# Block means of the last three head pairs: from GpSimd additions over loaded blocks to strips and a sum on TensorE

## What was changed

Pairs 5 to 7 now go the way of pairs 0 to 4. Their strips are summed on TensorE in feed-forward steps 1, 3 and 6, and the strips are added in steps 2, 4 and 7, each in PSUM bank 6, between `hidden` and `project`. GpSimd spreads the means in steps 2, 4 and 7. The block loads, GpSimd's additions and the transfers of the means are gone, with their buffers and semaphores. The core of the diff:

```diff
+    SUMS_C0 = {1: 5, 3: 6, 6: 7}
+    GATHER_C0 = {2: 5, 4: 6, 7: 7}
@@ sync (the DMA queue)
-            load_blocks(2)
             load_v(5)
...
                 if s == 2:
                     load_qk(7)
-                    place_means(5)
-                    load_blocks(3)
-                if s == 5:
-                    place_means(6)
-                    place_means(7)
@@ gpsimd, feed-forward step s
-                if s in (0, 3):
-                    steps = block_means(2 + s // 3, s // 3, steps)
+                if s in GATHER_C0:
+
+                    pool.wait_ge(w_lo, s + 3)
+                    put_means(GATHER_C0[s])
+                    pool.wait_ge(mean_put, GATHER_C0[s] + 1)
@@ tensor
-            def sum_blocks(i, m):
+            def sum_blocks(i, bank):
 
                 pe.wait_ge(v_in[i % 4], 128 * (i // 4 + 1))
                 pe.wait_ge(consts, SEL_DONE)
-                pe.wait_ge(q_kept, 4)
-                if m >= LAG_P:
-                    pe.wait_ge(p_kept, m - LAG_P + 1)
                 if i >= 1:
                     pe.wait_ge(mean_kept, i)
                 for a in range(GROUPS):
                     for quarter in range(4):
                         j = 4 * a + quarter
-                        mm = pe.matmul(banks[4][32 * quarter:32 * quarter + 32, 0:2 * DH],
+                        mm = pe.matmul(bank[32 * quarter:32 * quarter + 32, 0:2 * DH],
                                        blk[0:WCOLS, NBLK - 2 * j:NBLK - 2 * j + 32], vwin[0:WCOLS, i % 4, j, :, 0:DH],
                                        start=a == 0, stop=a == GROUPS - 1)
                 mm.then_inc(mean_summed, 1)
...
+                if m in SUMS_AT or m in GATHER_AT:
+                    pe.wait_ge(q_kept, 4)
+                    if m >= LAG_P:
+                        pe.wait_ge(p_kept, min(m - LAG_P + 1, LEAD))
@@ values
-                    if i < 5:
-                        pe.wait_ge(mean_put, i + 1)
-                    else:
-                        pe.wait_ge(mean_in[i % 4], 32)
+                    pe.wait_ge(mean_put, i + 1)
@@ tensor, feed-forward step s
                 hidden(s, 1)
                 if s >= 1:
+                    if s in SUMS_C0 or s in GATHER_C0:
+                        pe.wait_ge(attn_out, LEAD + s)
+                    if s in SUMS_C0:
+                        sum_blocks(SUMS_C0[s], banks[6])
+                    if s in GATHER_C0:
+                        gather_means(GATHER_C0[s], banks[6])
                     project(s - 1, 0)
                 if n is not None:
+                    pe.wait_ge(sums_kept, done_before(SUMS_C0, s + 1) + len(SUMS_AT))
+                    pe.wait_ge(mean_kept, done_before(GATHER_C0, s + 1) + len(GATHER_AT))
                     turn_p(n)
@@ vector, feed-forward step s
                 if 1 <= s <= N_GROUPS - LEAD:
                     normalise(LEAD + s - 1)
+                if s in SUMS_C0:
+                    keep_sums(SUMS_C0[s], banks[6])
+                if s in GATHER_C0:
+                    keep_means(GATHER_C0[s], banks[6])
                 hidden_low(s)
```

More of the change, by code:

```diff
@@ L91, in longformer_block @@
     probT = at("probT", [P, 2, GROUP, P], F32, o); o += 4096
-    vmean = at("vmean", [4 * NBLK, 2, DH], F32, o); o += 512
     blk = at("blk", [P, NBLK + 32], F32, o); o += (NBLK + 32) * 4
@@ L114, in longformer_block @@
     hs = at("hs", [P, 2, 2, TOK], F32R, XT + 65536)
-    vblk = at("vblk", [4 * NBLK, BLOCK, DH], F32, XT + 24576)
     qk_nat = [at("qk_nat0", [P, 2, ST, 2, DH], F32, 26112), at("qk_nat1", [P, 2, ST, 2, DH], F32, 26112 + 6144),
@@ L142, in longformer_block @@
     v_in = [sem(f"v_in{i}") for i in range(4)]
-    mean_in = [sem(f"mean_in{i}") for i in range(4)]
-    vblk_in = sem("vblk_in")
     theta_in, g_in, ch_in = sem("theta_in"), sem("g_in"), sem("ch_in")
@@ L152, in longformer_block @@
     consts = sem("consts")
-    vsum_step, vmean_done = sem("vsum_step"), sem("vmean_done")
     mean_summed, sums_kept, mean_gathered = sem("mean_summed"), sem("sums_kept"), sem("mean_gathered")
@@ L185, in longformer_block @@
     k_rows = k.rearrange("b h (t p) d -> p t (b h) d", p=P)
-    v_blocks = v.rearrange("b h (n r) d -> (b h n) (r d)", r=BLOCK)
     w1_v = w_ch1.rearrange("(k p) f -> p k f", p=P)
@@ L273, in _ @@
         def _(sp):
[L274 to L280, removed]
             def load_qk(i):
@@ L312, in load_w @@
                 sp.dma_start(w_raw[:, slot, 1], w_ch2[bass.ds(f * P, P), :]).then_inc(w_in[slot], 16)
[L314 to L322, removed]
             load_qk(0)
@@ L459, in put_means @@
                                  mean_lead[WCOLS:SCOLS, i % 2].unsqueeze(1).broadcast_to([NBLK, QT, 2, DH])).then_inc(mean_put, 1)
[L461 to L472, removed]
             def w_low(m, r):
@@ L510, in _ @@
             ln_power(0)
-            steps = 0
             for s in range(STEPS):
@@ L778, in sum_blocks, with gather_means @@
                 mm.then_inc(mean_summed, 1)
-            def gather_means(i, m):
+            def gather_means(i, bank):
                 pe.wait_ge(sums_kept, i + 1)
-                pe.wait_ge(p_kept, min(m - LAG_P + 1, LEAD))
-                pe.matmul(banks[4][WCOLS:P, 0:2 * DH], sel[:, :], mean_sums[:, :],
+                pe.matmul(bank[WCOLS:P, 0:2 * DH], sel[:, :], mean_sums[:, :],
                           start=True, stop=True).then_inc(mean_gathered, 1)
@@ L864, in lead @@
                     turn_qk(m)
+                if m in SUMS_AT or m in GATHER_AT:
+                    pe.wait_ge(q_kept, 4)
+                    if m >= LAG_P:
+                        pe.wait_ge(p_kept, min(m - LAG_P + 1, LEAD))
                 if m in SUMS_AT:
-                    sum_blocks(SUMS_AT[m], m)
+                    sum_blocks(SUMS_AT[m], banks[4])
                 if m in GATHER_AT:
-                    gather_means(GATHER_AT[m], m)
+                    gather_means(GATHER_AT[m], banks[4])
                 if LAG_V <= m:
@@ L1183, in ln_centre, with keep_sums @@
                                          op0=ALU.subtract, op1=ALU.mult).then_inc(ln_centred, 1)
-            def keep_sums(i):
+            def keep_sums(i, bank):
                 dve.wait_ge(mean_summed, i + 1)
@@ L1189, in keep_sums, with keep_means @@
                     dve.wait_ge(mean_gathered, i)
-                dve.tensor_copy(mean_sums[:, :], banks[4][:, 0:2 * DH]).then_inc(sums_kept, 1)
-            def keep_means(i):
+                dve.tensor_copy(mean_sums[:, :], bank[:, 0:2 * DH]).then_inc(sums_kept, 1)
+            def keep_means(i, bank):
                 dve.wait_ge(mean_gathered, i + 1)
@@ L1197, in keep_means @@
                 dve.tensor_copy(mean_lead[WCOLS:WCOLS + NBLK, i % 2].rearrange("p h d -> p (h d)"),
-                                banks[4][WCOLS:WCOLS + NBLK, 0:2 * DH]).then_inc(mean_kept, 1)
+                                bank[WCOLS:WCOLS + NBLK, 0:2 * DH]).then_inc(mean_kept, 1)
             def ln_tile(n):
@@ L1242, in lead @@
                 if m in SUMS_AT:
-                    keep_sums(SUMS_AT[m])
+                    keep_sums(SUMS_AT[m], banks[4])
                 if m in GATHER_AT:
-                    keep_means(GATHER_AT[m])
+                    keep_means(GATHER_AT[m], banks[4])
                 if m < LEAD and m % GROUPS == GROUPS - 1:
```

## What the kernel has to compute

```python
block, window = (32, 16)
k_sum = k.reshape(B, H, nb, block, D).max(axis=3)
v_sum = v.reshape(B, H, nb, block, D).mean(axis=3)      # the block means of this change
scores_l = where(|i - j| < window, scale * q @ k.T, -1e9)
scores_s = scale * q @ k_sum.T + log(block)
a = softmax([scores_l, scores_s])
x = a @ concatenate([v, v_sum], axis=2)                  # heads side by side: (B, S, 512)
x = x + relu(layer_norm(x) @ w_ch1) @ w_ch2              # feed-forward, width 2048
theta = x @ w_theta
u = x + w_tok_r @ (x * cos(theta)) + w_tok_i @ (x * sin(theta))
out = u + relu(u @ w_ch)
```

## The kernel as it stood

| | |
|---|---|
| median of three runs | 550.27 us |
| the profiled execution's own time | 550.09 us |
| its span on the profile | 548.2 us |
| TensorE busy | 524.7 us (96%) |
| VectorE, ScalarE, GpSimd busy | 216.0, 200.9, 211.8 us |
| granted TensorE clock, mean | 0.994 |
| chain that ended last | TensorE 90%, VectorE 4%, ScalarE 3% |

### Profiler output for the unedited kernel

The page is one execution under the profiler, slowest core; times in us unless marked ns, Lnnn a source line. Parts: engine busy times, 40 slices in busy tenths (PEclk is TensorE's granted clock), DMA queues, the critical chain, the costliest instruction groups (busy, mean ns, idle before and its releaser), DMA issues.

```text
span 548.2 us, 9181 instructions
## 1 busy us (share of the span) xinstructions
PE 524.7 (96%) x3586; PEld 431.5 (79%) x3586; DVE 216.0 (39%) x563; ACT 200.9 (37%) x411; POOL 211.8 (39%) x186
## 2 busy tenths in 40 slices
PE   3888789999999999999999999999999999999998
PEld 2667668887888788888887888888888888888886
DVE  3676934334443334333333313223444443712212
ACT  1665455445534326344434424251433231500000
POOL 3111663734235738393846566451511102000000
PEclk9998899999999999999999999999999999999999
DMA  9989955322224232222333322312444416634511
GB/s 181 176 167 230 199 121 146 85 67 66 79 98 133 77 117 77 78 78 77 108 117 127 111 78 77 115 39 77 173 173 172 161 56 247 267 135 150 198 74 39
DMA packets 84083, 67.76 MB, mean 124 GB/s; under 512 B 47880, under 2 KB 72712, under 8 KB 82312
## 3 DMA queue, kind: packets, MB, share of 16 engines
q1 hardware_dynamic: 83240, 64.55, 41.1%
q0 software_dynamic: 800, 2.62, 1.2%
HBM read 54.13 MB, written 12.58 MB: 122 GB/s over the span
## 4 chain that ended last, share of the span: by engine, by line
PE 90%; DVE 4%; ACT 3%; issue 1%; DMA 1%; SPq 0%; ACTq 0%; DVEq 0%
PE bank L732 77%; PE bank L738 4%; PE bank L808 3%; PE bank L849 2%; ACT prob L567 1%; PE bank L825 1%; DVE x L1276 1%; PE bank L756 1%; PE bank L760 1%; DVE low L1137 1%; DMA qk_nat<-in_q 1%; PE bank L775 1%; DVE xT L1211 0%; ACT probT L575 0%; DVE kT L1124 0%
## 5 line engine op out<-in xcount | busy, mean ns | idle before, releaser
L732 PE MATMUL bank<-xT,w1s 128*128 128x512 f32 (+1 forms) x588 | 144.0, 390 | 0.0
L732 PE MATMUL bank<-w2s,hs 128*128 128x512 f32 x576 | 142.7, 393 | 0.5 <-DVE hs L1282 0.5
L732 PEld LDWEIGHTS bank<-w2s,hs 128*128 128x128 f32 x576 | 106.7, 188 | 22.6 <-DVE hs L1282 1.0
L732 PEld LDWEIGHTS bank<-xT,w1s 128*128 128x128 f32 x588 | 106.9, 188 | 21.7 <-issue 0.2
L477 POOL TENSOR_TENSOR w1s<-w_raw,w1s 128x512 fp32r<-128x512 f32 x48 | 62.7, 1306 | 145.0 <-ACT w2s L604 144.7
L732 PE MATMUL bank<-zs,tokT 128*128 128x512 f32 x432 | 103.5, 393 | 0.3 <-DVE x L1276 0.3
L732 PEld LDWEIGHTS bank<-zs,tokT 128*128 128x128 f32 x432 | 80.1, 188 | 16.7 <-issue 0.5
L1282 DVE SCALAR_TENSOR_TENSOR hs<-bank,hs 128x512 fp32r<-128x512 f32 x48 | 33.2, 691 | 102.1 <-ACT hs L639 102.1
L639 ACT ACTIVATE hs<-bank 128x512 fp32r<-128x512 f32 x48 | 28.7, 598 | 115.0 <-PE bank L732 115.0
L479 POOL TENSOR_TENSOR w2s<-w_raw,w2s 128x512 fp32r<-128x512 f32 x48 | 64.6, 1346 | 0.0
L567 ACT ACTIVATE prob<-low,row_low 128x120 f32<-128x120 f32 x96 | 30.2, 386 | 50.1 <-DVE row_low L1137 50.1
(11 more groups left out here) (103 smaller groups left out, 525.0 us busy)
## 6 DMA issues: line engine op xcount, KB each, us to landing
w_raw<-in_moe_w_ch SPq DMA_DIRECT2D x96, 256.0 KB, 3.0
tok_split<-tokT SPq DMA_DIRECT2D x6, 1536.0 KB, 5.3
tokT<-tok_split SPq DMA_DIRECT2D x6, 1536.0 KB, 6.5
qk_nat<-in_k SPq DMA_DIRECT2D x16, 192.0 KB, 3.6
qk_nat<-in_q SPq DMA_DIRECT2D x16, 192.0 KB, 4.5
vwin<-in_v SPq DMA_DIRECT2D x16, 176.0 KB
out<-y_out POOLq DMA_DIRECT2D x10, 256.0 KB, 2.9
tok_raw<-in_moe_w_tok_r SPq DMA_DIRECT2D x6, 384.0 KB, 3.2
```

The source lines that it names most:

```text
L732: mm = pe.matmul(dst, lhs(a), rhs(b), start=first and i == 0, stop=last and i == 2)
```

## Expected

TensorE was taken to bound the kernel in the first feed-forward steps. Three pairs at 1.05 us add 3.2 us, at most 4.3 us, and the removal gives nothing: 553.4 us, range 552.1 to 554.7 us.

## Timing with the edit

Change in run time: +1.0%.

The changed kernel took 557.18 us, the median of four runs from 555.86 to 559.49 us, against 550.05 us for the kernel before beside it: a ratio of 1.0105, 95% interval 1.0056 to 1.0153. It is about 1% slower, the interval excludes no change, and the time lies above the 552.1 to 554.7 us of the prediction. The profiled execution took 555.99 us.

A forecast was written before the change was run, and what follows sets the result against it.

The forecast's parts named there:

- TensorE bounds these steps, and what is added there moves the end.: First feed-forward steps: TensorE waits once for 0.3 us from 90 to 270 us, so added work moves the end about equally.
- What is removed lies off the path.: GpSimd's additions, 5.5 us each, block loads and six small transfers of the means: removing them gives nothing.
- The rival: Attention lead: freed transfers shrink stalls by more than the 3 us added, to about 549.5 us; given little, faster 0.06.
- The copies of VectorE and GpSimd fit beside the stream.: VectorE's six copies, near 0.3 us each, fit beside the next projection; GpSimd's three, near 1.5 us each, in idle time.
- the 0.1 us a pair: Before the strips: the new wait for the normalised x may add 0.1 us a pair.
- 0.8 us a strip and 0.25 us a gathering: TensorE's feed-forward stream: estimated cost of each pair's added matmuls, 3 x 1.05 = 3.2 us for three pairs.
- at most 1.44 us a pair: TensorE's feed-forward stream: upper bound for the added matmuls, 3 x 1.44 = 4.3 us for three pairs.
- The 1.04 us a pair: Strips of the five pairs already done on TensorE: 5.2 us busy, held to include a tail that a dense stream hides.
- The granted clock stays full there.: First feed-forward steps: the granted clock stands at full where the change acts; no time was counted for it.
- 3.15 us forecast: TensorE's feed-forward stream: three pairs of strips and gatherings at 1.05 us each, given as 3.2 us.
- the 4.4 us that the range allowed: Whole kernel: the slow end of the predicted range, 554.7 us.

## Looking back

### Why the kernel became slower, and by more than predicted

The main cause is the matmuls put into TensorE's stream in feed-forward steps 1 to 7, where that stream has no gaps: three strips (24 small instructions that sum one pair's v) and three gatherings (two small instructions that add a pair's strips). With them alone added to the kernel before, and everything else left in place, steps 2 to 7 grew by 3.72 us, as in the whole change (3.71 and 3.72 us in two traces). With step 1's strip, three strips at 1.0 us and three gatherings at 0.56 us make 4.7 us. The kernel with this addition alone took 556.4 us against 550.4 us, the whole change 555.3 us against the same 550.4 us.

Point by point:

- *TensorE bounds these steps, and what is added there moves the end.* Right from step 2 on. After the change its matmuls still waited once for 0.3 us between 90 and 270 us, and all else in steps 2 to 7 was the added work. But that window leaves out step 1, at 73 to 81 us, where the first strip went, and the waits of step 0 right ahead of it: TensorE's slice there read 8, not 9.
- *What is removed lies off the path.* Right for those steps: with loads, additions and transfers taken out and nothing in their place, steps 2 to 7 took 46.65 us, exactly as before, and the kernel got no faster (551.5 against 550.4 us, ratio 1.0003 to 1.0064). One reading under it was too wide: a wait of TensorE does name a DMA, 6.5 us for the first q and k at the start of the program. It comes long before the loads that were given up (the first was issued at 45.75 us) and was as long after the change.
- *The rival: the loads given up shorten the lead, the attention groups ahead of the feed-forward steps, to about 549.5 us.* It did not show. Step 1 began at 73.12 and 72.13 us in two traces of the kernel before and at 73.08 and 71.84 us in two of the changed kernel.
- *The copies of VectorE and GpSimd fit beside the stream.* Right: no wait on them appeared. In step 1 the normalised x was written by 78.40 us, 0.4 us ahead of the strips, so the 0.1 us a pair that was allowed for that wait was not needed.
- *0.8 us a strip and 0.25 us a gathering, at most 1.44 us a pair, so 3.2 to 4.3 us.* This is the term that failed: a pair costs 1.58 us. A strip's own issue was sized right at 0.80 us, a gathering's too low at 0.34 us (the trace before has 0.34 us for it too, 26.47 to 26.81 us), and the edges were left out. Placed between two runs of 128*128 matmuls, each insertion lengthened the run before it by 0.09 us and the one behind it by 0.13 us. With the same work moved between scores and values, which are small-tile matmuls too, a strip cost 0.79 us and a gathering 0.33 us, and steps 2 to 7 were 1.1 us shorter than in the changed kernel; with step 1's strip counted at the same 0.23 us that is 1.3 us. Moved instead behind the transposes of 128*120 tiles, also float32, nothing was won (8.90 against 8.92 us for a step).
- *Where the prediction took these sizes from.* The 1.04 us a pair was a mean, and what was above 0.8 us in it was mostly not a tail that a dense stream hides: two of the five strips in the lead took 1.25 and 1.35 us (the second while the granted clock was 0.5 to 0.6), the other three 0.86 us with the next matmuls 0.79 to 0.80 us behind their start. So the 0.8 us came out right for a reason that holds only in small part, and the upper bound of 1.44 us bounded nothing. The trace before also held the edge: six matmuls of a 128*128 run take 1.49 us behind the small-tile values (75.99 to 77.48 us) and 1.37 us behind another such run (77.48 to 78.85 us).
- *The granted clock stays full there.* This failed too; the sum had the clock at nothing. In the changed kernel it fell to the lower of its two levels (1.2 of 2.4 GHz; 0.51 granted from 74 to 76 us) at the head of step 1. Six matmuls took 2.91 instead of 1.64 us, a loss of 1.27 us. The waits just ahead don't tell the two kernels apart: in the 8 us before step 1 TensorE was busy for 4.8 us in all eight traces, and the clock then held in both of the kernel before and fell in the other six. The kernel before had its low stretch earlier, between 48 and 64 us (mean 0.79 and 0.89 in two traces), where the lead's waits took up a part of it: eight transposes took 1.91 instead of 1.04 us and the values behind them 1.14 instead of 0.69 us, and the wait that followed was 1.34 instead of 2.24 us.

Term by term: 3.15 us forecast, 1.3 us more at the edges of the insertions and 0.3 us more for the gatherings make the 4.7 us; in the first two traces the clock in step 1 adds 1.3 us, and the spans differ by 6.1 us. The remaining 1 us up to the 7.1 us between the first medians lies within the scatter of the runs. Over more runs the medians differ by 4.9 us: above the 4.4 us that the range allowed, near the matmuls' 4.7 us, and too coarse to show what the moved low stretch costs the kernel as a whole.

What stays open is why the clock's low stretch moves. All five traces without the block loads have it in step 1 and not between 48 and 64 us; both of the kernel before have it there and not in step 1. That speaks for the removal. Yet the kernel that kept the loads and only added the matmuls has it in both places, although its first added matmul comes after step 1's slow ones. "Chance" and "the lighter lead" were not told apart.

The Trainium skill, "TensorEngine Tiling (Array Packing)", section "Key Properties", says that a change of tiling mode drains TensorE. The 0.22 us at each insertion between 128*128 runs agrees with that in kind, and the page gives no size. But by its wording the strip's 96*32 between 64*64 scores and 120*64 values should drain as well, and there no cost showed; the measurement decides. Tile shape and kind of matmul (the 128*128 runs take operands written as fp32r, the strips float32 in two instructions each) changed together here, so which of them costs was not separated.

### What to carry to other kernels

Where an engine's stream has no gaps, moving work onto it from idle engines costs its full issue and its edges: 4.7 us here for work that GpSimd and the DMA queues did in their idle time. If small-tile matmuls must go into such a stream, try them next to other small-tile matmuls before putting them between full-array runs: here that saved 0.22 us at each of six places. What such a group costs is read from start to start of its neighbours, one group at a time, and not from a mean over busy times, which may hold a slow one. And look at what was longer on either side of an insertion before taking its own length as the price. A window that is meant to show that an engine never waits has to begin where the change begins.

### What the runs showed of the hardware

- A run of 24 float32 instructions on 96*32 tiles, 128 columns each, held TensorE for 0.79 to 0.80 us at each of its places in the feed-forward steps; its edges against 128*128 runs cost 0.22 us more, against 64*64 and 120*64 runs nothing that can be seen.
- Matmuls right behind a stretch with waits can run at the lower clock although nothing in them changed: step 1 without any added matmul took 9.21 us against 7.90 us, with TensorE busy for 4.8 of the 8 us ahead of it in both.
